# A fused attention and mixing kernel: block sums in pairs, one product for masks and logarithm, one difference for the first mixes, and a new order of phase one

### What is the reference?

```python
# 1. attention: each query sees the 31 keys nearest to it and one summary of each of 24 blocks
k_sum = k.reshape(B, H, nb, 32, D).max(axis=3)
v_sum = v.reshape(B, H, nb, 32, D).mean(axis=3)
scores_l = where(|i - j| < 16, scale * q @ k.T, -1e9)
scores_s = scale * q @ k_sum.T + log(32)
a = softmax(concatenate([scores_l, scores_s]))
x = a @ concatenate([v, v_sum])
# 2. channel mix: x_prev is x moved by one token
xk = mu_k * x + (1 - mu_k) * x_prev
xr = mu_r * x + (1 - mu_r) * x_prev
v = relu(xk @ w_k) ** 2 @ w_v
x = sigmoid(xr @ w_r) * v
# 3. mixer
u = x + (relu(x.T @ w_tok1) @ w_tok2).T
out = u + relu(u @ w_ch1) @ w_ch2
```

### What does the change do?

The mask and the logarithm become one product: rows 0 to 63 of `lm` are an identity that is repeated, rows 64 to 66 are ones for the three parts of the logarithm, and row 96 holds the mask at the edge of the sequence. The window keys and block maxima are copied to `KW` for all groups from 2 on (before: from 5 on). Block sums of values are made for two head pairs in one call in phase one. Both maxima of a group are one operation on two banks, and the scaling of the maxima and the inversion of the sums are calls of their own. For the first tile GpSimd makes one difference x - x_prev, from which VectorE makes both mixes (before: ScalarE scales x, VectorE adds the other term, for each). All three pieces of the first tile's receptance product are made chunk by chunk in phase one (before: two of three). The order of loads, and of all engines up to the end of the first dense tile, is written out by hand, and the dense products of that tile stand between groups 5 to 8.

```diff
+    DIRECT = 2
+    LOGROW, EDGE = 64, 96
+    MROWS = EDGE + 1
+        wmask = KW[0][0:QU, 0, 0:WIN]
+        mb = sb("mb", [MROWS, HALVES, SL, KC], BF16, scope=att)
+        lm = sb("lm", [MROWS, HALVES, P], BF16, scope=att)
-        bank = [ctx.enter_context(nc.psum_tensor(f"bank{i}", [P, 512], F32)) for i in range(8)]
+        psum = ctx.enter_context(nc.psum_tensor("psum", [P, 8, 512], F32))
 
         def kmax_count(n):
...
-            load_vnat(0, 0)
-            load_v(0)
             load_k(sp, 2)
             load_q(sp, 2)
+            load_vnat(0, 0)
             load_vnat(0, 1)
+            load_k(sp, 3)
+            load_v(0)
+            load_vnat(0, 2)
+            load_vnat(0, 3)
             load_v(1)
-            load_k(sp, 3)
             load_q(sp, 3)
-            load_vnat(0, 2)
             load_v(2)
             load_group(4)
-            load_vnat(0, 3)
-            load_v(3)
             load_k(sp, 4)
             load_q(sp, 4)
+            load_k(sp, 5)
             load_group(0)
+            load_v(3)
+            load_means(sp, 4)
             load_v(4)
-            load_means(sp, 4)
-            load_k(sp, 5)
+            load_v(5)
+            load_group(1)
+            load_vnat(1, 0)
+            load_k(sp, 6)
...
 
                 b, half, p = bh(n)
                 at = TT * half
                 kt = KT[n % 3][:, at:at + WIN]
                 pool.wait_ge(k_in[n % 3], 16 * (n // 3 + 1))
-                if n >= PRE + 2:
+                if n >= DIRECT + 2:
                     pool.wait_ge(scored, n - 1)
+                else:
+                    pool.wait_ge(dve_const, MASKS)
                 pool.tensor_copy(KW[n % 2][:, :, 0:WIN],
                                  bass.AP(kt.tensor, kt.offset, [list(kt.ap[0]), [QU, GU], [1, WIN]])).then_inc(kw_made, 1)
+
+            def window_means(n):
+
+                b, half, p = bh(n)
                 pool.wait_ge(kmaxed, kmax_count(n))
                 pool.tensor_copy(KW[n % 2][:, :, WIN:KC],
                                  Kmax[:, p, :].unsqueeze(1).broadcast_to([P, GU, NSUM])).then_inc(kw_made, 1)
 
+            def windows(n):
+                window_keys(n)
+                window_means(n)
+
+            def norm_head(n, h):
+                pool.wait_ge(inverted, n + 1)
+                pool.tensor_tensor(Pr[n % 2][:, h, :, 0:KC], Pr[n % 2][:, h, :, 0:KC],
+                                   ri[:, n % 2, SL * h:SL * h + SL].unsqueeze(2).broadcast_to([P, SL, KC]),
+                                   ALU.mult).then_inc(normed, 1)
+
             def norm(n):
-                pool.wait_ge(inverted, n + 1)
-                for h in range(2):
-                    pool.tensor_tensor(Pr[n % 2][:, h, :, 0:KC], Pr[n % 2][:, h, :, 0:KC],
-                                       ri[:, n % 2, SL * h:SL * h + SL].unsqueeze(2).broadcast_to([P, SL, KC]),
-                                       ALU.mult).then_inc(normed, 1)
+                norm_head(n, 0)
+                norm_head(n, 1)
+
+            def difference(c):
+
+                pool.wait_ge(o_kept, c + 1)
+                pool.tensor_tensor(Xr[:, c, :], X[:, c, 1:1 + TT], X[:, c, 0:TT], ALU.subtract).then_inc(d_made, 1)
...
-            norm(0)
-            norm(1)
-            norm(2)
+            window_keys(2)
+            window_means(2)
+            norm_head(0, 0)
+            norm_head(0, 1)
+            window_keys(3)
+            norm_head(1, 0)
+            norm_head(1, 1)
+            window_means(3)
+            difference(0)
+            norm_head(2, 0)
+            norm_head(2, 1)
+            difference(1)
+            window_keys(4)
+            window_means(4)
+            norm_head(3, 0)
+            norm_head(3, 1)
+            difference(2)
             mix_low(0, 1, 0)
-            norm(3)
             mix_low(0, 1, 1)
-            norm(4)
-            windows(5)
+            window_keys(5)
+            window_means(5)
             mix_low(0, 1, 2)
+            difference(3)
+            norm_head(4, 0)
+            norm_head(4, 1)
             group_low(0, 0)
             group_low(0, 1)
-            mix_low(0, 1, 3)
             group_low(0, 2)
             group_low(0, 3)
-            for t in range(TILES):
+            mix_low(0, 1, 3)
+            window_keys(6)
+            window_means(6)
+            window_keys(7)
+            group_low(1, 0)
+            norm_head(5, 0)
+            window_means(7)
+            norm_head(5, 1)
+            group_low(1, 1)
+            window_keys(8)
+            group_low(2, 0)
+            group_low(2, 1)
+            window_means(8)
+            group_low(2, 2)
+            norm_head(6, 0)
+            group_low(2, 3)
+            group_low(1, 2)
+            norm_head(6, 1)
...
-            def first_means(p):
-
-                act.wait_ge(vsummed, p + 1)
+            def spread_means(p):
+
+                act.wait_ge(vsummed, p // 2 + 1)
                 if p >= 3:
                     act.wait_ge(attended, p - 2)
-                part = bank[6][BLK * p:BLK * p + NSUM, 0:P]
-                act.activation(VW[p % 3][WIN:KC, :, :], part.unsqueeze(1).broadcast_to([NSUM, GU, P]), ACT.Copy,
+                act.activation(VW[p % 3][WIN:KC, :, :],
+                               bank[6][BLK * p:BLK * p + NSUM, 0:P].unsqueeze(1).broadcast_to([NSUM, GU, P]), ACT.Copy,
                                scale=1.0 / BLK).then_inc(vw_means, 1)
-                rows = slice(BLK * p, BLK * p + BLK)
+
+            def first_means(i):
+
+                act.wait_ge(vsummed, i + 1)
+                rows = slice(2 * BLK * i, 2 * BLK * i + 2 * BLK)
                 act.activation(Vm[0][rows, :], bank[6][rows, 0:P], ACT.Copy, scale=1.0 / BLK).then_inc(vm_made, 1)
...
-            def first_xr(c):
-                act.wait_ge(mu_in, 16)
-                act.wait_ge(o_kept, c + 1)
-                act.activation(Xr[:, c, :], X[:, c, 1:1 + TT], ACT.Copy, scale=mu[:, c:c + 1]).then_inc(xr_scaled, 1)
...
             const(dve.memset(X[:, :, 0:1], 0.0))
             const(dve.memset(onesb[:, :], 1.0))
-            const(dve.memset(lp[:, :, :], 0.0), True)
+            const(dve.memset(mb[:, :, :, :], 0.0))
+            const(dve.memset(lm[:, :, :], 0.0), True)
             for rows in (3, 2, 1):
-                const(dve.memset(lp[0:rows, :, :], log_parts[rows - 1]), True)
-            const(dve.memset(mb[:, :, :, WIN:KC], 0.0))
+                const(dve.memset(mb[LOGROW:LOGROW + rows, :, :, WIN:KC], log_parts[rows - 1]), True)
+            const(dve.memset(lm[LOGROW:LOGROW + 3, :, :], 1.0))
+            const(dve.memset(lm[EDGE:MROWS, 0, 0:QU], 1.0))
+            const(dve.memset(lm[EDGE:MROWS, 1, QU:P], 1.0))
+            const(dve.memset(mb[EDGE:MROWS, 0, 0, 0:NEAR], FAR))
+            const(dve.memset(mb[EDGE:MROWS, 1, SL - 1, WIN - NEAR:WIN], FAR))
             dve.wait_ge(pool_const, 2)
-            const(dve.tensor_copy(identb[:, :], ident[:, :]))
-            dve.wait_ge(pool_const, 7)
-            for half in range(HALVES):
-                const(dve.tensor_copy(mb[:, half, :, 0:WIN], wmask.unsqueeze(1).broadcast_to([P, SL, WIN])), True)
-            const(dve.memset(mb[0:QU, 0, 0, 0:NEAR], FAR))
-            const(dve.memset(mb[QU:P, 1, SL - 1, WIN - NEAR:WIN], FAR))
+            const(dve.tensor_copy(lm[0:QU, :, :].rearrange("p a (b q) -> p (a b) q", q=QU),
+                                  ident[0:QU, 0:QU].unsqueeze(1).broadcast_to([QU, 4, QU])))
+            dve.wait_ge(pool_const, 5)
+            const(dve.tensor_copy(mb[0:QU, :, :, 0:WIN].rearrange("p a s k -> p (a s) k"),
+                                  wmask.unsqueeze(1).broadcast_to([QU, HALVES * SL, WIN])))
...
-                banks = pair_of(n)
-                for h in range(2):
-                    dve.tensor_reduce(mx[:, z, SL * h:SL * h + SL],
-                                      bank[banks[h]][:, 0:SL * KC].rearrange("p (s k) -> p s k", k=KC),
-                                      AXX, ALU.max).then_inc(mx_made, 1)
-                dve.wait_ge(mx_made, 2 * n + 2)
+                first = pair_of(n)[0]
+                dve.tensor_reduce(mx[:, z, :].rearrange("p (h s) -> p h s", h=2),
+                                  psum[:, first:first + 2, 0:SL * KC].rearrange("p h (s k) -> p h s k", k=KC),
+                                  AXX, ALU.max).then_inc(mx_made, 1)
+
+            def negate(n):
+                z = n % 2
+                dve.wait_ge(mx_made, n + 1)
                 dve.tensor_scalar(nm[:, z, :], mx[:, z, :], -SCALE, None, ALU.mult).then_inc(nm_made, 1)
...
+
+            def invert(n):
+                z = n % 2
                 dve.wait_ge(summed, n + 1)
                 dve.reciprocal(ri[:, z, :], rs[:, z, :]).then_inc(inverted, 1)
 
@@ -805,14 +931,23 @@
                 dve.tensor_copy(W(slot, 0), raw(slot)).then_inc(raw_hi, 1)
 
             def first_xr(c):
-                dve.wait_ge(xr_scaled, c + 1)
```

(296 more changed lines are left out.)

179 lines of the change are left out of this document (94 added, 85 removed).

### What does the profiler show before the change?

The page is one execution under the profiler, slowest core; times in us unless marked ns, Lnnn a source line. Parts: engine busy times, 40 slices in busy tenths (PEclk is TensorE's granted clock), DMA queues, the critical chain, the costliest instruction groups (busy, mean ns, idle before and its releaser), DMA issues.

```text
span 506.4 us, 7746 instructions
## 1 busy us (share of the span) xinstructions
PE 478.6 (95%) x3124; PEld 411.1 (81%) x3124; DVE 218.2 (43%) x363; ACT 151.9 (30%) x351; POOL 149.2 (29%) x146
## 2 busy tenths in 40 slices
PE   8766989989999999989997999999999999999996
PEld 7533778868887888878886988989989988999995
DVE  5427676775555554466435733221221212221112
ACT  3644453445545544343220222101111101201110
POOL 2226898944334432254233830300000000000000
PEclk9989999999999999999997999999999999999999
DMA  8989202302222100421232201001000200020002
GB/s 278 319 282 289 80 25 81 100 30 63 63 63 63 30 1 1 146 83 38 88 84 64 62 1 40 23 7 57 1 0 1 62 1 0 1 62 1 0 1 62
DMA packets 22898, 33.62 MB, mean 66 GB/s; under 512 B 1936, under 2 KB 12880, under 8 KB 22864
## 3 DMA queue, kind: packets, MB, share of 16 engines
q1 hardware_dynamic: 22432, 32.74, 21.4%
q10 hardware_dynamic: 432, 0.40, 0.2%
HBM read 29.10 MB, written 3.15 MB: 64 GB/s over the span
## 4 chain that ended last, share of the span: by engine, by line
PE 85%; DVE 8%; POOL 2%; ACT 2%; issue 2%; DVEq 0%; ACTq 0%
PE bank L1040 25%; PE bank L1042 24%; PE bank L1041 24%; PE bank L1117 2%; PE bank L1079 2%; PE bank L1100 2%; POOL Pr L376 1%; PE bank L1129 1%; DVE mx L774 1%; PE bank L1236 1%; DVE mixt L816 1%; PE bank L1141 1%; DVE rs L785 1%; PE bank L1086 1%; PE bank L1241 1%
## 5 line engine op out<-in xcount | busy, mean ns | idle before, releaser
L1040 PE MATMUL bank<-xkr,Wa 128*128 128x384 f32 x320 | 110.0, 344 | 0.0
L1042 PE MATMUL bank<-xkr,Wa 128*128 128x384 f32 x320 | 107.7, 337 | 0.0
L1041 PE MATMUL bank<-xkr,Wa 128*128 128x384 f32 x320 | 107.3, 335 | 0.0
L1040 PE MATMUL bank<-Wa,hid 128*128 128x512 f32 x192 | 78.5, 409 | 1.2 <-DVE hid L830 1.2
L1042 PE MATMUL bank<-Wa,hid 128*128 128x512 f32 x192 | 76.7, 399 | 0.0
L1041 PE MATMUL bank<-Wa,hid 128*128 128x512 f32 x192 | 76.3, 397 | 0.0
L1026 DVE SCALAR_TENSOR_TENSOR hid<-bank,hid 128x384 fp32r<-128x384 f32 x48 | 26.8, 558 | 110.9 <-ACT hid L728 110.7
L728 ACT ACTIVATE hid<-bank 128x384 fp32r<-128x384 f32 x48 | 23.6, 491 | 165.3 <-PE bank L1042 165.3
L1040 PEld LDWEIGHTS bank<-xkr,Wa 128*128 128x128 f32 x320 | 60.1, 188 | 2.8 <-issue 0.6
L1041 PEld LDWEIGHTS bank<-xkr,Wa 128*128 128x128 f32 x320 | 60.2, 188 | 2.4 <-issue 0.2
L1042 PEld LDWEIGHTS bank<-xkr,Wa 128*128 128x128 f32 x320 | 60.0, 188 | 0.0
(11 more groups left out here) (107 smaller groups left out, 675.3 us busy)
## 6 DMA issues: line engine op xcount, KB each, us to landing
RawA<-in_w SPq DMA_DIRECT2D x5, 1024.0 KB, 9.3
RawA<-in_w SPq DMA_DIRECT2D x20, 256.0 KB, 2.7
VW<-in_vwin SPq DMA_DIRECT2D x16, 288.0 KB, 3.7
KT<-in_k SPq DMA_DIRECT2D x8, 400.0 KB, 3.6
Vnat<-in_vnat SPq DMA_DIRECT2D x8, 384.0 KB, 7.2
out_x<-X SPq DMA_DIRECT2D x12, 256.0 KB, 2.8
QT<-in_q SPq DMA_DIRECT2D x14, 192.0 KB, 3.4
RawT<-in_w SPq DMA_DIRECT2D x10, 256.0 KB, 4.3
```

Of the source, the lines that this page charges most:

```text
L1040: pe.matmul(dst, left[0], right[0], start=start, stop=False)
L1041: pe.matmul(dst, left[0], right[1], start=False, stop=False)
L1042: return pe.matmul(dst, left[1], right[0], start=False, stop=stop)
```

### How fast was the old version?

| | |
|---|---|
| time, median of 3 runs | 512.21 us (510.06 to 512.65) |
| profiled execution: its own time | 508.17 us |
| profiled execution: span | 506.4 us |
| TensorE matmul busy | 478.6 us (95%) |
| VectorE, ScalarE, GpSimd busy | 218.2, 151.9, 149.2 us |
| chain that ended last | TensorE 85%, VectorE 8%, GpSimd 2%, ScalarE 2% |

### Did it help?

Faster: a run takes 4.4% less time than it did.

The changed kernel takes 488.73 us (median of 4 runs, 487.4 to 489.77) against 511.49 us for the kernel before (median of 4 runs, 510.06 to 512.65). The ratio is 0.9555, with a 95% interval of 0.9514 to 0.9596. The profiled executions, of 487.74 and 508.17 us, have spans of 486.0 and 506.4 us.

A forecast was written before the change was run, and what follows sets the result against it. The prediction took TensorE, busy for 95% of the span, as the bound, with GpSimd limiting the gain. From 512.2 us it took 8 us for filled waits and 1.5 us for the logarithm's product: 502.7 us, range 496 to 509.5.

The forecast's parts named there:

- mostly on phase one: Attention groups before the first dense tile: the change acts mostly there, where TensorE idles 18.2 of the first 200 us.
- About half of the 18.2 us filled, 8 us: Phase one: dense products and receptance pieces placed into TensorE's softmax and turn waits fill about half the idle time, 8 us.
- The product of the logarithm: Two 196 ns products per group disappear; from group 9 on, 14 are worth at most 2.7 us, counted as 1.5 us.
- What limits the gain is GpSimd: Phase one: GpSimd, full from 60 to 70 us, gets some 9 us more, largely before 40 us where it had room.
- The opposite outcome, about 520 us: Added 9 us on GpSimd delay weight remainders, dense products wait, nothing is filled: about 520 us; slower given 0.08.

### Why was the prediction wrong?

The forecast was 502.7 us, from 512.2 us, with a range of 496 to 509.5 us: 8 us for filled waits in phase one and 1.5 us for a product less. The measured time was 488.7 us. The main cause of the gain is that a new order of the instructions fills or removes TensorE's waits, and it acts in two places. Of the 20.4 us between the profiled executions 11.7 us are in phase one (the span up to VectorE's first gate of the first tile) and 7.8 us in the last dense tile. The direction was right, and the largest term nearly so, but the last tile's term was missing.

- **The missing term, and the main miss: the order of the last dense tile.** The prediction took the change to act "mostly on phase one" and looked for idle time in the first 200 us only. TensorE had 27.8 us of idle time in the span, 18.2 us of it in the first 200 us, and of the 9.6 us left two waits of the last tile were 5.4 us: 4.0 us for the low part of the turned u, behind three casts on VectorE, and 1.4 us for the low part of x. The diff moved the turns and products to later slots, and the sum ahead of the casts. In the old kernel these lines alone removed both waits and took its median from 512.26 to 499.96 us, some of it by a higher clock. Taken out of the new kernel they raised it from 488.7 to 495.5 us, and these 5.4 us of waits came back. In the two profiles the tile's stretch fell by 7.8 us, from 64.2 to 56.4 us; the other 2.4 us are the half clock of 6.8 us that began during the wait in the old kernel's profile. Even the 495.5 us lie just outside the range, so this term is the larger part of the miss and not all of it.
- **"About half of the 18.2 us filled, 8 us": nearly right, and a little low.** With the new order, but block sums, mask products and window copies much as before, TensorE ran the same number of instructions, 876, up to the first tile's gate in 95.7 us instead of 105.1 us. Its idle time fell from 18.0 to 8.2 us. The order of phase one (with the one difference for the mixes and the joined maxima) is worth 9.4 us, and is the largest single part of the profiled 20.4 us.
- **The parts that save work save little time.** Block sums made in turns, one product for mask and logarithm, and key windows copied from group 2 on bring the other 2.3 us of phase one. With them TensorE is busy for 81.5 us instead of 87.5 us up to that gate, but it idles for 11.9 us instead of 8.2 us. Block sums in turns save 4.5 us of TensorE's time against one pair after another, and with them one after another the kernel took 489.05 us, with the gate at 93.39 us instead of 93.41 us. As that execution had the higher clock in phase one, up to 1.7 us of cost may be hidden there.
- **The product of the logarithm, "14 of them are worth at most 2.7 us; I count 1.5 us": too much.** In the two full tiles behind phase one there are 14 instructions less, and the time fell by 0.4 us, from 106.0 to 105.6 us. With a second product put back in each place it was 106.06 us. So one costs some 30 ns where TensorE is full, not the 196 ns of its row. That is the length of one product from start to end, and it overlaps with its neighbours: at 135.16 us in the old kernel's timeline of TensorE such a product starts, and the next one at 135.19 us.
- **"What limits the gain is GpSimd": not by the copies that the change adds.** The forecast priced the copies of key windows, and the differences for the mixes, at some 9 us of GpSimd's work. Up to the first tile's gate GpSimd was busy for 68.0 us instead of 65.1 us, and a copy took 697 ns in the mean of the first nine, not 1189 ns. Without the copies of groups 2 to 4 the kernel was no faster (491.1 us, gate at 93.9 us). The opposite outcome, about 520 us, did not begin to show. But GpSimd may limit phase one by another way that the prediction did not name, told below: it stretches VectorE's instructions.
- **The rest is the clock.** The medians differ by 22.8 us and the profiled executions by 20.4 us. The old kernel's timed runs beside the experiments had a mean granted clock of 0.98 to 0.99 but for one, the new kernel's 0.989 to 0.996.

What now sets the end of phase one is read from the trace, not tested. The chain of waits of the kernel after goes through a load of weights that lands at 52 us, and from there through VectorE, ScalarE and TensorE in turn, and TensorE is busy for only 3.09 us from 60 to 65 us. No GpSimd instruction stands in that part of the chain. But seven VectorE instructions on it, between 61 and 93.3 us, take 1.26 to 1.65 us each, while the same ones take 0.17 to 0.62 us at other times in phase one, and GpSimd is at work beside each of the seven. That is some 7 us in sum. A run with less of GpSimd's weight remainders there would show whether they hold up the end of phase one.

### What carries over to other kernels?

Before a forecast, add up the bottleneck engine's waits over the whole span, and hold every hunk of the diff against them: here a few moved lines, far from the part that the change is named for, removed 5.4 us of waits, and 2.4 us of half clock in the profile. Price an instruction that goes away in a full stretch by the distance of starts, and work that goes away ahead of a wait far below its length, until something shows that the wait shortens with it (here 6.0 us less of TensorE's work brought 2.3 us). A wait of the bottleneck engine behind another engine's filler work (here casts that are needed much later) shrinks when the bottleneck gets one more product first (4.2 of 5.4 us here), and goes when the filler is put behind as well.

### What did the runs show of the hardware?

- **Products on different column strips overlap.** Block sums have 32 columns of results each, and every pair has its own strip. Issued in turns, the sums of two pairs take 1.50 us and those of four 1.52 us; one pair after another 2.40 and 4.21 us. The Trainium skill, "TensorE: Matmul & The Clock Gate", Part 3 on packing small matmuls, says that matmuls at different tile positions run concurrently in the array. The trace agrees; here they overlapped in full only when issued in turns.
- **A tiny VectorE operation can take as long as GpSimd's.** The scaling of 128x6 maxima takes 0.16 to 0.17 us in 11 of its 16 times in the kernel after, but 1.26 us twice. In its timeline of VectorE:

```profile
60.98 1.26 DVE L901 TENSOR_SCALAR nm<-mx 128x6 f32<-128x6 f32 x1
62.15 0.94 DVE L885 TENSOR_REDUCE Kmax<-KT 128x24 f32<-128x768 f32 x1
```

and in that of GpSimd:

```profile
59.34 2.86 POOL L431 TENSOR_TENSOR Wa<-RawA,Wa 128x512 fp32r<-128x512 f32 x2
62.17 0.78 POOL L412 TENSOR_TENSOR Pr<-Pr,ri 128x360 f32<-128x360 f32 x1
```

  The scaling ends as GpSimd's weight remainders end (62.24 and 62.20 us), and the other one too (87.11 and 87.08 us). The three of 0.26 to 0.52 us also end within 0.05 us of the end of a GpSimd instruction, and the 11 short ones ran while GpSimd was idle. The reduction behind it, 0.94 us, is not stretched. The Trainium skill, "SBUF — State Buffer", section "Who interferes with whom", says that some VectorE operations, `tensor_scalar` among them, can take a port pair that is shared with GpSimd and then block until its instruction is over if that came first, while reductions do not; the trace agrees. Larger operations are longer beside GpSimd's work too. In VectorE's timeline one kind of operation, first with GpSimd idle, then beside a weight remainder:

```profile
68.27 0.55 DVE L959 SCALAR_TENSOR_TENSOR relu<-relu 128x384 f32<-128x384 f32 x1
...
78.32 1.64 DVE L959 SCALAR_TENSOR_TENSOR relu<-relu 128x384 f32<-128x384 f32 x1
```

- **The clock can fall at a wait, but does not each time.** In the wait of 3.6 us in the last tile of the old kernel's profile the granted clock fell to the half level, and stayed there for 6.8 us in all. The new kernel with that order put back had the same wait of 3.6 us and a granted clock of 1.00 over the whole stretch. So what a stall costs in clock differed between two executions with the same wait.
